# The product of k with its suffix decay on GpSimd instead of VectorE, in a linear-attention and two-MoE kernel

### What is the reference?

```python
f = 1.0 / (1.0 + np.exp(-f_logit))                 # q, k, v, f: (2, 8, 768, 48)
for t in range(S):
    state = f[:, :, t, :, None] * state + np.einsum('bhd,bhe->bhde', k[:, :, t], v[:, :, t])
    y[:, :, t] = np.einsum('bhd,bhde->bhe', q[:, :, t], state)
x = y.transpose(0, 2, 1, 3).reshape(B * S, H * D)  # 1536 x 384
h = x @ w_in                                       # 384 x 2048
x = (h * np.tanh(log1p(exp(h)))) @ w_out           # 2048 x 384
e = np.argmax(x @ w_gate, axis=1)                  # eight experts, top 1, capacity 384
out = gate_w * (np.maximum(x_e @ w1[e], 0) @ w2[e])
```

### What was edited?

GpSimd makes the product of kh and k for all twelve chunks, VectorE none. GpSimd walks through PROLOGUE too, for the "mix" item of chunk 0 that stands in it; its "gate" items begin at piece 2 (FIRST), as before. The load of the next q and k into a buffer waits for this product as well as for the scores.

```diff
             def load_qkv(T):
                 if T >= 2:
                     sp.wait_ge(s_am, T - 1)
+                    sp.wait_ge(s_kh, T - 1)
                 sp.dma_start(qkk[:, T % 2], qkk_in[:, T]).then_inc(s_q[T % 2], 16)
...
         def _(pool):
...
-            for item in OPENING + BODY + TAIL:
-                if item[0] == "gate":
+            for item in PROLOGUE + OPENING + BODY + TAIL:
+                if item[0] == "mix":
+                    T = item[1]
+                    pool.wait_ge(s_q[T % 2], 16 * (T // 2 + 1))
+                    pool.wait_ge(s_PS, T + 1)
+                    nc.gpsimd.tensor_tensor(kh[:, T % 2, 0:DM], kh[:, T % 2, 0:DM], kk(T), ALU.mult).then_inc(s_kh, 1)
+                elif item[0] == "gate" and item[1] >= FIRST:
                     k = item[1]
...
             def mix(T):
                 dve.wait_ge(s_q[T % 2], 16 * (T // 2 + 1))
                 dve.wait_ge(s_P, T + 1)
                 vec.tensor_tensor(qd[:, T % 2], qd[:, T % 2], qT(T), ALU.mult).then_inc(s_qd, 1)
-                dve.wait_ge(s_PS, T + 1)
-                vec.tensor_tensor(kh[:, T % 2, 0:DM], kh[:, T % 2, 0:DM], kk(T), ALU.mult).then_inc(s_kh, 1)
```

### What does the profiler show before the change?

The page is one execution under the profiler, slowest core; times in us unless marked ns, Lnnn a source line. Parts: engine busy times, 40 slices in busy tenths (PEclk is TensorE's granted clock), DMA queues, the critical chain, the costliest instruction groups (busy, mean ns, idle before and its releaser), DMA issues.

```text
span 480.9 us, 8937 instructions
## 1 busy us (share of the span) xinstructions
PE 428.2 (89%) x3440; PEld 399.6 (83%) x3440; DVE 334.7 (70%) x656; ACT 242.6 (50%) x484; POOL 136.0 (28%) x112
## 2 busy tenths in 40 slices
PE   2577799999999999999999999905999999999994
PEld 1354588999889999899999999804999999999993
DVE  1586779887886766876666888652877867967831
ACT  3182567766654546554466666520643644553420
POOL 0520212324314423124333375140022033023112
PEclk9797999999999999999999999965999999999998
DMA  8999663830023030200070010019286676667200
GB/s 287 409 359 393 232 191 113 279 94 2 11 84 110 35 94 1 65 30 33 23 261 0 3 49 1 0 55 329 92 278 210 220 250 213 248 202 258 81 31 31
DMA packets 31477, 68.00 MB, mean 141 GB/s; under 512 B 2612, under 2 KB 22092, under 8 KB 31040
## 3 DMA queue, kind: packets, MB, share of 16 engines
q1 hardware_dynamic: 24640, 53.09, 32.7%
q10 hardware_dynamic: 4480, 9.49, 5.2%
q0 software_dynamic: 2304, 4.74, 2.7%
HBM read 55.47 MB, written 14.19 MB: 145 GB/s over the span
## 4 chain that ended last, share of the span: by engine, by line
PE 76%; DMA 10%; DVE 5%; issue 4%; ACT 1%; POOL 1%; POOLq 0%; SPq 0%; ACTq 0%; DVEq 0%
PE acc L1272 21%; PE bank L1255 20%; DMA xs<-dispatched 8%; PE bank L1317 7%; PE acc L1317 7%; PE bankA L1232 3%; PE bank L1304 3%; PE bankA L1304 3%; PE bankA L1170 2%; PE bankA L1152 2%; PE bankA L1255 2%; PE acc L1284 1%; PE bankA L1154 1%; DMA nl<-in_f_logit 1%; PE bank L1206 1%
## 5 line engine op out<-in xcount | busy, mean ns | idle before, releaser
L481 POOL TENSOR_SCALAR mu<-mu 128x384 f32<-128x384 f32 x64 | 79.9, 1248 | 179.8 <-ACT mu L603 179.7
L871 DVE TENSOR_TENSOR g_raw<-mh,ml 128x384 f32<-128x384 f32 x64 | 35.9, 562 | 48.7 <-ACT ml L611 48.3
L1272 PE MATMUL acc<-w_out_hi,g_hi 128*128 128x392 f32 x192 | 65.7, 342 | 0.7 <-DVE g_lo L884 0.5
L961 DVE TENSOR_TENSOR w_lo<-stage,w_hi 128x768 fp32r<-128x768 f32 x64 | 59.7, 953 | 9.1 <-ACT w_hi L620 9.1
L1272 PE MATMUL acc<-w_out_hi,g_lo 128*128 128x392 f32 x192 | 65.2, 340 | 0.0
L1272 PE MATMUL acc<-w_out_lo,g_hi 128*128 128x392 f32 x192 | 65.2, 340 | 0.0
L1255 PE MATMUL bank<-xT_hi,w_in_hi 128*128 128x384 f32 x177 | 64.5, 365 | 0.6 <-issue 0.4
L500 POOL DMA_INDIRECT out<-xa,tok x24 | 28.5, 1189 | 126.0 <-DVE xa L992 108.1
L1255 PE MATMUL bank<-xT_lo,w_in_hi 128*128 128x384 f32 x177 | 59.5, 336 | 0.0
L1255 PE MATMUL bank<-xT_hi,w_in_lo 128*128 128x384 f32 x177 | 59.4, 336 | 0.0
L613 ACT ACTIVATE g_hi<-g_raw 128x384 fp32r<-128x384 f32 x64 | 33.6, 525 | 44.0 <-DVE g_raw L871 44.0
(11 more groups left out here) (164 smaller groups left out, 1034.9 us busy)
## 6 DMA issues: line engine op xcount, KB each, us to landing
stage<-in_moe_w SPq DMA_DIRECT2D x16, 1536.0 KB, 7.6
qkk<-in_qk SPq DMA_DIRECT2D x12, 704.0 KB, 4.6
dispatched<-far SPq DMA_DIRECT2D x4, 1158.0 KB, 10.7
xs<-dispatched SPq DMA_DIRECT2D x8, 579.0 KB, 7.3
vt<-in_v SPq DMA_DIRECT2D x12, 384.0 KB, 4.3
w_in_raw<-in_moe_w_in ACTq DMA_DIRECT2D x4, 768.0 KB, 9.6
w_turned<-in_moe_w_out_turned ACTq DMA_DIRECT2D x1, 3072.0 KB, 18.0
w_out_raw<-in_moe_w_out ACTq DMA_DIRECT2D x2, 1536.0 KB, 16.6
```

Of the source, the lines that this page charges most:

```text
L481: nc.gpsimd.tensor_scalar(mu[:, n % 2], mu[:, n % 2], E20, None, ALU.min).then_inc(s_um, 1)
L871: vec.tensor_tensor(g_raw[:, (n - 1) % GR], mh[:, (n - 1) % 2], ml[:, (n - 1) % 2], ALU.mult).then_inc(s_g, 1)
L961: vec.tensor_tensor(lo[:, part], stage[m][:, part], hi[:, part].bitcast(FP32), ALU.subtract).then_inc(s_lo, 1)
L1272: last = mm(acc_bank[j][:, 0:WO], gT[a][:, n % GR, j * P:(j + 1) * P], w[b][:, f], start=(f == 0 and a == b), stop=(f == NF1 - 1 and a == 1))
```

### How long did it take before?

| | before |
|---|---|
| time, median of 3 runs | 482.64 us (481.05 to 482.66) |
| profiled execution: its own time, its span | 482.74 us, 480.9 us |
| TensorE busy | 428.2 us (89%) |
| VectorE busy | 334.7 us (70%) |
| ScalarE busy | 242.6 us (50%) |
| GpSimd busy | 136.0 us (28%) |
| chain that ended last | PE 76%, DMA 10%, DVE 5%, issue 4% |

### What did the forecast say?

TensorE was taken to set the end after the opening, so opening changes up to about 40 us pass through. Late bounds, net of the 2.2 us early gain, gave +5.5 us, later products nothing: 488 us, range 484 to 493.

### Faster or slower?

Run time went up by 2.2%.

| | before | after |
|---|---|---|
| time, median of 6 runs each | 482.61 us (481.05 to 484.45) | 493.61 us (491.76 to 494.82) |
| ratio, 95% interval | | 1.0221 (1.0201 to 1.0242): slower |
| profiled execution: time, span | 482.74, 480.9 us | 491.76, 489.7 us |

The profiled execution after is the fastest of its six, so the traces show 8.8 us (489.7 - 480.9) of the 11.0 us between the medians.

What follows compares the result with a forecast made beforehand.

Steps and rivals of the forecast that it cites:

- the order of GpSimd: Opening: products of chunks 0 and 1 precede gate 2's bound, chunk 2's precedes gate 3's; gate 2's exponential moves 24.98 to 27.4.
- The gain at the start: Opening: without VectorE's 3.23 us product, kd starts at about 16.7 instead of 18.90 us, about 2.2 us gained.
- A product: One kh and k product on GpSimd: estimated 1.25 us, as the min of the same 128x384, probably more.
- The opening does not absorb any of this: Strongest way to the other side: opening absorbs the late bounds, only the removed stall counts, 480.5 us.
- the sum of 5.5 us: Whole kernel: +5.5 us, early gain already taken off, later products adding nothing; 488 us predicted.
- The late bounds: Opening: bounds behind products move its last y from 38.62 to about 44 us; +5.5 us after the early gain.
- VectorE's end of gate 3: Opening: another product and bound, 4.4 us, bring gate 3 to 36.4 and this to 38.8 instead of 33.33 us.
- the 3.23 us product of chunk 0: Opening: VectorE's first product, beside GpSimd's 3.2 us bounds, after which TensorE waited 5.02 us for kd; its removal gains 2.2.
- The later products: After the opening: they go before a min with some 3 us of room and cost nothing.

### Why the time came out twice as far off as forecast

**The main cause.** The kernel became 11.0 us slower (ratio 1.0221) chiefly because GpSimd also makes three gate bounds in the opening, 3.2 us each, and the products came to stand ahead of them: the bounds come late, and while they run they hold VectorE's instructions of two SBUF tiles. With all products on GpSimd and those bounds moved to VectorE, the kernel took 485.86 us beside 482.48 (ratio 1.0073); moving the bounds alone changed nothing that can be measured (ratio 1.0007). So bounds and products on the same engine make about 1.5 of the 2.2%, and the products by themselves the other 0.7%.

**What held.** The forecast said slower, by the order of GpSimd: the products of chunks 0 and 1 stand before the bound of gate 2, that of chunk 2 before gate 3. The trace has that: ScalarE waits 4.84 us and 4.27 us for those bounds. The gain at the start was forecast as 2.2 us and is 2.1 (kd starts at 16.82 instead of 18.90 us). ScalarE was to end gate 3 at 38.8 us and ended it at 38.80. A product was put at 1.25 us and takes 1.0 to 1.3. The opening does not absorb any of this: with the first four products alone on GpSimd the kernel was 1.49% slower.

**The step that failed: the sum of 5.5 us (488 us).** The measured time, 493.61 us, lies just over the range that ended at 493, and the sum was half of what came. Three terms were too small, by 1.1, 1.6 and 0.8 us:

1. The late bounds, put at 5.5 us, cost 6.6 us. The forecast let VectorE's end of gate 3 start at 38.8 us, as soon as ScalarE had its logarithm, where it had started at 33.33. ScalarE did end there (37.64 + 1.16 = 38.80 us), 6.56 us later than before (32.24), but VectorE was still in qd, held until 40.02 us by the bound of gate 4, and started at 39.94. In the kernel before VectorE had also come 1.09 us behind ScalarE, after a kd that the same bound held to 1.54 us: the forecast counted this delay in the time before and dropped it from the time after. It had the clue in hand: the 3.23 us product of chunk 0 beside a bound was counted as a stall that would go away, and not as something that would strike the next pair of instructions. The same hold also spoils the obvious repair: with the bounds of gates 2 and 3 put ahead of the products the kernel was still 1.78% slower, since qd and kd of chunk 0, held by the bounds, then took 2.07 and 3.36 us, and VectorE's end of gate 3, held by the bound of gate 4, 3.75 us.
2. "The later products go before a min that has some 3 us of room: nothing." They cost 1.6 us. The min has that room, VectorE has not. In the first twelve of the 64 MLP steps VectorE also splits the weights, and a product on GpSimd lengthens an instruction of two SBUF tiles beside it: qd takes 1.50 us in the median chunk instead of 0.68. MLP steps 2, 7 and 11 start 0.3, 0.5 and 0.7 us later each; with the last eight products alone on GpSimd the same three steps lose the same, and the kernel is 0.49% slower. After step 11 nothing more is lost: TensorE waits only 0.7 us in all from there to 265 us, as little as before.
3. The product of chunk 3 lies on the path to the first MLP step, and GpSimd takes longer for it. TensorE's state update waits 2.02 us after the sums instead of 1.22: ScalarE's decay ends at 54.59 us, GpSimd's product at 55.98, where VectorE's product ended 0.6 us after the decay. This 0.8 us was not in the forecast.
```profile
49.24 0.88 PE L1206 MATMUL bank<-vt,kh 128*64 128x96 f32 x16 [1.22 <-issue]
...
54.74 1.24 POOL L476 TENSOR_TENSOR kh<-kh,qkk 128x384 f32<-128x384 f32 x1 [15.04 <-ACT kh L560]
56.08 0.88 PE L1210 MATMUL bank<-vt,kh 128*64 128x96 f32 x16 [2.02 <-issue]
```

The 6.6 and 0.8 us, less 0.6 us that came back where VectorE's reduction ahead of chunk 3 no longer waited for TensorE, and 0.2 us of longer waiting just ahead of the step, make 7.0 us at the first MLP step. With 1.6 us in the first twelve steps and 0.2 after them, the profiled execution's 8.8 us is accounted for.

The other 2.2 us between the medians are not. Five of the six runs of the change had a mean granted TensorE clock of 0.946 or 0.947 instead of the profiled 0.958. Two other traces show where a lower clock costs time. With the first four products alone on GpSimd, in an execution at 0.945, TensorE's nine matmuls of the first MLP step took 3.06 us where they took 1.82, in a stretch granted 0.56 of the clock. In an execution of the change at 0.950 those of the third step took 2.88 us instead of 1.76, at 0.57. So one such step costs 1.1 to 1.2 us. But that execution of the change took 490.94 us, less than the one at 0.958, its first gates having landed 0.9 us earlier, and no run held the clock fixed: how much of the 2.2 us it is stays open.

Lateness and holding were not separated to the end either. In the trace of the change the lateness of ScalarE's gate 3, 6.56 us, is nearly the whole of the 6.6 us. But bounds of gates 2 and 3 moved ahead of the products cut the loss at the first MLP step only from 7.0 to 4.2 us; bounds off GpSimd cut it to 0.6. The first removes the lateness of those two bounds and makes other holds, the second removes both.

### What carries over to other kernels?

Before work is moved to an engine that is idle 70% of the time, write down that engine's order around it: what comes to stand behind the new work, and who waits for that. Then look in the old trace for instructions on the neighbouring engine that are several times their usual length, and ask what ran beside them: a stall seen once there can strike again wherever the same pair meets. A share of busy time of 28% told nothing of either.

### What did the runs show of the hardware?

A VectorE instruction that reads two SBUF tiles waits for a GpSimd instruction that is running: beside the bounds of 3.2 us a kd of 0.69 us took 2.91, a qd 3.37, and a scalar_tensor_tensor of 1.35 us, which reads two SBUF tiles too, 3.75. Where the same engine read a PSUM bank and one SBUF tile, a bound beside it changed nothing: in the kernel before, the masked scores at 29.59 and 30.19 us took 0.68 us each inside the bound from 28.90 to 32.02 us:
```profile
28.90 3.12 POOL L477 TENSOR_SCALAR fb<-nl 128x1152 f32<-128x1152 f32 x1 [10.11 <-DVE nl L743]
29.59 0.68 DVE L777 TENSOR_TENSOR at<-bankA,cst 128x512 f32<-128x512 f32 x1
30.19 0.68 DVE L778 TENSOR_TENSOR at<-bankA,cst 128x512 f32<-128x512 f32 x1
```
The Trainium skill, page "SBUF — State Buffer", section "Who interferes with whom", says the same: a VectorE "instruction with two SBUF inputs contends with a GpSimd instruction that reads SBUF", and one with at most one SBUF input, outside VectorE's 2-port modes, does not. The traces agree, with those numbers.

It goes the other way too: with the products on GpSimd the bound of gate 2, which began at 24.43 us while VectorE's qd ran until 25.01, took 3.56 us; with the first four products alone on GpSimd, in an execution where qd had ended before it, it took 3.13.

Between two GpSimd instructions one waiting VectorE instruction gets in, and the next waits again: kd ended at 36.73 us, just after the first of two bounds from 33.30 to 39.71 us (the second is recorded from 36.39), and qd, right behind it, at 40.02 us, after the second.

GpSimd took 1.13 us in the median for a product that took VectorE 0.55, and 1.17 us in the median for a min with one input of the same size. One input was no cheaper there than two. A bound of 128x1152, also of one input, took GpSimd 3.12 us and VectorE 1.30 (two in 2.60).
